# One-hot behind the ranks, ScalarE copies ahead of its scaling, v of the first tile first, the last two FFN features tile by tile

### Which function is being tuned?

```python
for t in range(S):
    state = gamma * state + einsum('bhd,bhe->bhde', k[:, :, t], v[:, :, t])
    y[:, :, t] = scale * einsum('bhd,bhde->bhe', q[:, :, t], state)
x = y as rows (N, 512)
logits = x @ w_gate                      # 8 experts
e = argmax(logits); gate_w = softmax(logits)[e]
pos = rank of the token among those of its expert; kept if pos < capacity
x = gate_w * (relu(x @ w1[e]) @ w2[e])   # 512 -> 1024 -> 512, 0 if not kept
h = relu(x @ w_in)                       # 512 -> 2048
out = h * h @ w_out                      # 2048 -> 512
```

### What does the change do?

It does four things. The one-hot of tile t-1 is made in iteration t, directly behind its rank, and no longer in iteration t+1 behind the next mask; the quarter of a weight split (`split_first`) moves ahead of `keep_y`. On ScalarE `copy_rows` moves ahead of `scale_q`, `scale_q` waits only for the first piece of the constants (which now holds `sdec` too), and a one-column copy is put ahead of everything. The first loads come in another order: v of tile 0, then k of tile 0 on a semaphore of its own, then kT and q of tile 1, and only then the rest of the constants. In the feed-forward layer the `down` products of features 14 and 15 run tile by tile, both features of a tile one after the other.

```diff
@@ -45,7 +45,7 @@
 def constant_layout(B, H, S, D):
 
     C, NP = S // P, H // 2
-    sizes = [("krdec", C * H), ("causal", P), ("odec", NP * P), ("sdec", C * NP), ("ident", P), ("before", P),
+    sizes = [("krdec", C * H), ("sdec", C * NP), ("causal", P), ("odec", NP * P), ("ident", P), ("before", P),
              ("iota_e", H), ("select", H), ("token", B * C), ("pair", 2 * B * C),
              ("iota_s", 2 * P), ("iota_i", NPLAN), ("full", MORE)]
     at, place = 0, {}
@@ -241,6 +241,7 @@
         q_scaled = sem("q_scaled")
         kq_landed = [sem(f"kq_landed{i}") for i in range(3)]
         kv_landed = [sem(f"kv_landed{i}") for i in range(3)]
+        first_k_landed = sem("first_k_landed")
         v_scaled = sem("v_scaled")
         scores_ready = sem("scores_ready")
         masked = sem("masked")
@@ -352,13 +353,15 @@
 
             load_kq(0)
             sp.dma_start(cst[:, 0:first], consts[:, 0:first]).then_inc(causal_landed, 16)
-            load_kv(0)
+            sp.dma_start(v_rows[0], tiles_in[0:P, 3 * BANK:4 * BANK]).then_inc(kv_landed[0], 16)
+            sp.dma_start(k_rows[0], tiles_in[0:P, 2 * BANK:3 * BANK]).then_inc(first_k_landed, 16)
+            load_kq(1)
             sp.dma_start(cst[:, first:], consts[:, first:]).then_inc(const_landed, 16)
             sp.dma_start(wg[:, :, :].rearrange("p k e -> p (k e)"), w_gate).then_inc(const_landed, 16)
             sp.dma_start(cap_i[:, :], capacity).then_inc(const_landed, 16)
-            for t in (1, 2):
-                load_kq(t)
-                load_kv(t)
+            load_kv(1)
+            load_kq(2)
+            load_kv(2)
             sp.wait_ge(const_ready, 1)
             sp.dma_start(slot_token.rearrange("(p r) o -> p (r o)", p=P), zero_i[:, :]).then_inc(table_zero, 16)
             for t in range(NT):
@@ -495,7 +498,7 @@
             def scale_q(t):
 
                 act.wait_ge(*landed(kq_landed, t))
-                act.wait_ge(const_landed, 48)
+                act.wait_ge(causal_landed, 16)
                 if t >= 2:
                     act.wait_ge(y_ready, t - 1)
                 for r in range(NP):
@@ -529,17 +532,20 @@
             def clear(lo, hi):
                 nc.scalar.memzero(y_sorted[:, lo * BANK:hi * BANK]).then_inc(y_cleared, 1)
 
+            act.wait_ge(ones_ready, 1)
+            nc.scalar.activation(parts[:, 0:1], ones[:, 0:1], ACT.Copy)
             scale_q(1)
+            act.wait_ge(const_landed, 48)
             nc.scalar.activation(before[:, :], const("before"), ACT.Copy).then_inc(before_ready, 1)
             for t in range(NT):
                 if chunk(t):
                     copy_state(t)
                 if 2 <= t < 6:
                     load_slab(t - 2)
+                if t:
+                    copy_rows(t - 1)
                 if t and t + 1 < NT and chunk(t + 1):
                     scale_q(t + 1)
-                if t:
-                    copy_rows(t - 1)
                 if 6 <= t < 10:
 
                     j, half = (t - 6) // 2, slice(t % 2 * SLAB // 2, (t % 2 + 1) * SLAB // 2)
@@ -724,16 +730,14 @@
                     nc.vector.tensor_copy(token_i[:, :], const("token"))
                     nc.vector.tensor_copy(pair[:, :, :].rearrange("p t a -> p (t a)"), const("pair"))
                     nc.vector.tensor_scalar(picked[:, :], const("iota_e"), float(N // P), None, ALU.mult)
-                if t >= 2:
-                    hot_slots(t - 2)
                 if t:
                     choose(t - 1)
+                if 7 <= t < 11:
+                    split_first(t - 7)
                 keep_y(t)
                 if t:
                     rank_tile(t - 1)
-                if 7 <= t < 11:
-                    split_first(t - 7)
-            hot_slots(NT - 2)
+                    hot_slots(t - 1)
             choose(NT - 1)
             rank_tile(NT - 1)
             hot_slots(NT - 1)
@@ -951,6 +955,8 @@
 
             def add_state(t):
 
+                if t == 0:
+                    pe.wait_ge(first_k_landed, 16)
                 for r, hp, lo, hi in heads():
                     done = nc.tensor.matmul(ps_state[lo:hi, r, :], k_rows[t % 3][:, r * P + lo:r * P + hi],
                                             v_dec[t % 2][:, r * P + lo:r * P + hi],
@@ -1089,17 +1095,31 @@
                             pe.wait_ge(acc_out[t], g + 1)
                         tt = slice(t * P, (t + 1) * P)
                         done = passes(ps_acc[t], (h_hi[:, f % 4, tt], h_lo[:, f % 4, tt]),
-                                      (w_hi[:, slot_w, w], w_lo[:, slot_w, w]), f == 0, f == FT - 1)
-                        if f == FT - 1 and t < TT - 1:
-                            done.then_inc(acc_ready, 1)
+                                      (w_hi[:, slot_w, w], w_lo[:, slot_w, w]), f == 0, False)
                     done.then_inc(f_down_done, 1)
 
+                def down_tiles():
+
+                    for t in range(TT):
+                        for f in (FT - 2, FT - 1):
+                            if t == 0:
+                                pe.wait_ge(f_h_ready, g * FT + f + 2)
+                            slot_w = (f // 4 * 2 + 1) % RING
+                            w = slice((f % 4) * BANK, (f % 4 + 1) * BANK)
+                            tt = slice(t * P, (t + 1) * P)
+                            done = passes(ps_acc[t], (h_hi[:, f % 4, tt], h_lo[:, f % 4, tt]),
+                                          (w_hi[:, slot_w, w], w_lo[:, slot_w, w]), False, f == FT - 1)
+                            if t == TT - 1:
+                                done.then_inc(f_down_done, 1)
+                            elif f == FT - 1:
+                                done.then_inc(acc_ready, 1)
+
                 LAG = 2
-                for f in range(FT + LAG):
-                    if f < FT:
-                        up(f)
+                for f in range(FT):
+                    up(f)
                     if f >= LAG:
                         down(f - LAG)
+                down_tiles()
 
 
 # ---- launch: numpy lays the arrays out; one core ----
```

### Where does the old version spend its time?

One profiled execution on the slowest core, in us unless ns is written; L12 is line 12 of the kernel. 1 busy time (PEld: TensorE's weight loads), 2 busy tenths in 40 slices (PEclk: granted clock), 3 DMA queues, 4 the chain that ended last, 5 costly groups with the idle time before them and its releaser, 6 DMA issues.

```text
span 556.8 us, 8851 instructions
## 1 busy us (share of the span) xinstructions
PE 507.2 (91%) x3089; PEld 437.2 (79%) x3089; DVE 286.2 (51%) x518; ACT 271.1 (49%) x425; POOL 134.0 (24%) x126
## 2 busy tenths in 40 slices
PE   4877775599999999999979999999999999999992
PEld 4665664499999999999968888888888888888881
DVE  2445455678868868877883234363333363343111
ACT  2434454565676676766763344363435354443210
POOL 1223331211011011012852122233212125222212
PEclk9889896599999999999999999999999999999997
DMA  8889611256557467476555312244242226000001
GB/s 302 284 266 314 197 58 40 88 214 265 197 217 264 165 250 264 151 264 236 113 189 211 121 78 75 98 127 152 75 151 75 75 80 221 0 0 0 0 0 75
DMA packets 21010, 82.86 MB, mean 149 GB/s; under 512 B 6912, under 2 KB 7168, under 8 KB 13824
## 3 DMA queue, kind: packets, MB, share of 16 engines
q1 hardware_dynamic: 17248, 70.54, 36.4%
q0 software_dynamic: 3168, 7.89, 3.7%
q10 hardware_dynamic: 576, 4.19, 2.2%
HBM read 76.25 MB, written 6.36 MB: 148 GB/s over the span
## 4 chain that ended last, share of the span: by engine, by line
PE 82%; POOL 4%; DVE 4%; issue 4%; DMA 3%; SPq 1%; ACT 1%; POOLq 0%; ACTq 0%
PE ps L314 45%; PE ps L334 16%; PE ps L336 8%; POOL records L466 3%; PE ps L947 2%; DVE relu L683 2%; PE ps L938 2%; PE ps L930 2%; DMA y_sorted<-tiles_in 1%; PE ps L972 1%; PE ps L1031 1%; PE ps L955 1%; PE ps L966 1%; DMA x_all<-x_rows 1%; DMA slot_rows<-x_all,row_block 1%
## 5 line engine op out<-in xcount | busy, mean ns | idle before, releaser
L314 PE MATMUL ps<-w_hi,h_split 128*128 128x512 f32 x384 | 125.3, 390 | 1.1 <-DVE h_split L886 1.1
L667 DVE TENSOR_TENSOR w_lo<-stage,w_hi 128x2048 fp32r<-128x2048 f32 x46 | 104.6, 2290 | 38.3 <-ACT w_hi L527 38.3
L314 PE MATMUL ps<-x_split,w_hi 128*128 128x512 f32 x384 | 118.4, 389 | 2.0 <-DVE x_split L872 2.0
L527 ACT ACTIVATE w_hi<-stage 128x2048 fp32r<-128x2048 f32 x54 | 102.2, 1909 | 13.3 <-PE ps L314 13.3
L886 DVE TENSOR_TENSOR h_split<-square,h_split 128x512 fp32r<-128x512 f32 x48 | 35.4, 743 | 134.7 <-POOL square L479 134.7
L479 POOL TENSOR_TENSOR square<-relu 128x512 f32<-128x512 f32 x48 | 57.9, 1210 | 176.6 <-ACT relu L633 175.9
L633 ACT ACTIVATE relu<-ps 128x512 f32<-128x512 f32 x48 | 28.7, 598 | 132.0 <-PE ps L314 132.0
L334 PE MATMUL ps<-x_split,w_hi 128*128 128x464 f32 x256 | 85.5, 387 | 1.3 <-DVE x_split L795 1.3
L314 PEld LDWEIGHTS ps<-x_split,w_hi 128*128 128x128 f32 x384 | 72.0, 188 | 17.3 <-DVE x_split L872 2.3
L314 PEld LDWEIGHTS ps<-w_hi,h_split 128*128 128x128 f32 x384 | 72.1, 188 | 16.7 <-issue 1.9
L334 PE MATMUL ps<-h_split,w_hi 128*128 128x464 f32 x256 | 83.9, 380 | 0.0
(11 more groups left out here) (122 smaller groups left out, 524.0 us busy)
## 6 DMA issues: line engine op xcount, KB each, us to landing
stage<-slabs SPq DMA_DIRECT2D x52, 1024.0 KB, 4.8
y_sorted<-tiles_in SPq DMA_DIRECT2D x22, 512.0 KB, 7.3
stage<-slabs ACTq DMA_DIRECT2D x4, 1024.0 KB, 8.7
x_all<-x_rows SPq DMA_DIRECT2D x12, 256.0 KB, 4.3
cst<-consts SPq DMA_DIRECT2D x1, 561.0 KB, 5.7
y_sorted<-tiles_in SPq DMA_DIRECT2D x2, 256.0 KB, 4.8
slot_rows<-x_all,row_block POOLq DMA_INDIRECT x18, 4.5
row_next<-slot_token SPq DMA_DIRECT2D x16, 0.5 KB, 2.4
```

The lines of the kernel that those rows point to most:

```text
L314: done = nc.tensor.matmul(out_ap, w[a], x[b], start=first and n == 0, stop=last and n == 2)
L527: return nc.scalar.activation(w_hi[:, j, :], stage[:, j, :], ACT.Copy)
L667: nc.vector.tensor_tensor(w_lo[:, j, :], stage[:, j, :], w_hi[:, j, :].bitcast(F32), ALU.subtract).then_inc(split_done, 1)
```

### How fast was the old version?

| | before |
|---|---|
| median of 3 runs | 553.89 us (553.81 to 558.65) |
| profiled execution | 558.65 us, its span 556.8 us |
| TensorE matmul (PE) busy | 507.2 us, 91% |
| VectorE (DVE) busy | 286.2 us, 51% |
| ScalarE (ACT) busy | 271.1 us, 49% |
| GpSimd (POOL) busy | 134.0 us, 24% |
| attention | 0 to about 97 us |
| experts | about 97 to 250 us |
| feed-forward layer | about 290 to the end |

### Did it help?

Change in run time: -3.2%.

The changed kernel takes 538.45 us (median of 4 runs, 536.17 to 540.99) against 556.27 us (4 runs, 553.81 to 559.15) in the same comparison: ratio 0.968, 95% interval 0.960 to 0.976. The prediction was 537 us, 532 to 543.

A forecast was written before the change was run, and what follows sets the result against it. In attention TensorE was taken to set the pace, but only once VectorE let it go. From 553.9 us, less 17 (one-hot wait), 1.5 (start) and 2.5 (end), plus 4 (loads, clock): about 537 us, range 532 to 543.

The forecast's parts named there:

- TensorE waits 17.3 us over 11 tiles before the one-hot product: Attention stage: making the one-hot an iteration earlier, behind the ranks, removes TensorE's whole wait before its product, 17 us.
- ScalarE must copy the router parts before it scales q: Attention stage: ScalarE must be free for the parts copy at once, so its 1.28 us of scaling may not stand ahead.
- The start gives 1.5 us: Kernel start: table load leaves the path, v lands ahead of k, tile 1's k and q ahead of large constants: 1.5 us.
- The end gives 2.5 us: Kernel end: evacuations spread tile by tile, last row store about 0.8 us behind the last product, near 546.6: 2.5 us.
- The loads take back 3 us: Attention loads: some 19 MB at 283 GB/s take 68 us, where the new pace wants near 65; 3 us given back.
- Lower clock takes 1 us: Stretches of lower clock: 1 us of the gain given back.

### Why was the prediction right?

The main cause of the gain is the order of one 0.34 us instruction on VectorE. Before, the one-hot stood behind the mask of the new tile, which waits for that tile's scores, and TensorE stood idle 1.65 us in each of ten tiles and 0.7 us behind the last, 17.3 us in all; the change takes the ten away. With only the one-hot put back in the changed kernel these 17.3 us return and the time is 552.02 us, ratio 0.993 (0.989 to 0.996) to the kernel before, where the full change has 0.968 (0.960 to 0.976).

Between the two profiles the time went like this: up to the scores of tile 2, 1.7 us; from there to those of tile 11, 15.1 us (nine of the ten waits, and 4.5 us of lower clock in the profile before, less a new stall of 4.4 us); to the end of attention 3.5 us (the tenth wait, and a stretch of lower clock before); in the experts and the feed-forward layer 0.6 us; behind the last product 1.7 us. Together 22.6 us, of which the medians show 17.8.

Point by point, of what the prediction said:

- *TensorE waits 17.3 us over 11 tiles before the one-hot product, and the whole of it goes, 17 us.* The mechanism was right, and the size nearly: 17.3 us became 0.7, so 16.6 went. The 17.3 us are ten waits of 1.65 us and one of 0.7 behind the last tile, which the new order can't take away. The pace is 5.14 us in place of 6.86. The stretches in which TensorE is the limit are now full: its products are busy 10.00 of 10 us in several windows.
- *ScalarE must copy the router parts before it scales q.* Right, as far as rows show it: with VectorE's order changed alone in the kernel before, the copy stands behind the scaling, the pace is 5.65 us, 0.5 us a tile worse, and the time 547.87 us, ratio 0.983 (0.977 to 0.990).
- *The start gives 1.5 us, as a table load leaves the path and v, kT and q land earlier.* Near in size, but in part by luck: the scores of tile 2 begin 1.7 us earlier, yet those of tile 1 only 0.7 us (11.69 for 12.37). The other 1.0 us falls between the two, where the kernel before waits 0.6 us for the copy of the router parts. Six profiles of kernels with the new start have the scores of tile 2 anywhere between 15.72 and 17.63 us, so a term of this size is within their spread. The table load left the path (it runs at 0.85 us, while nothing has landed). Its 1.28 us is in both traces; the Trainium skill, page "ScalarE: Activation LUTs", section "What ACT_TABLE_LOAD costs", has about 1283 ns for the load, and the traces agree. kT and q of tile 1 landed only at 9.6 us, so that this part gave less than its place in the order suggests.
- *The end gives 2.5 us, the last store going 0.8 us behind the end of the last product.* The mechanism was right, the term too large: it goes 1.96 us behind the last product's start, and with the old order of the last two features 3.70, so 1.74 us (one run). The last evacuation ended at 525.71 and GpSimd issued at 526.49; these 0.8 us from evacuation to issue were left out.
- *The loads take back 3 us, since at 283 GB/s the inputs are there only at 68 us.* A stall came, of 4.4 us (9.15 us between the scores of tiles 6 and 7, where 4.78 us is the distance without it): 3.5 us of waits, and 0.9 us that goes with a lower clock behind them. But this step's reason failed: 283 GB/s was what the slower kernel asked for in that stretch, and no ceiling. The new one moved 345 GB/s over 30 us, and the scores of tile 11 began at 66.38. The stall is a local pile-up, where weight slabs, inputs and row stores meet at 387 GB/s. The Trainium skill, page "DMA: Bandwidth & Descriptors", section "Specifications", gives a limit of about 358 GB/s per core to memory, half of what two cores share; 345 over 30 us lies near it and the 387 of a 9 us window above it, both with stores counted, so for this kernel, which runs on one core, 358 is no ceiling.
- *Lower clock takes 1 us.* In the balance this was the reverse: in the profile before, three of nine tiles had some 3 us each at a granted clock of 0.50 (1.2 GHz) and cost 1.5 us more each; in the one after, the only such stretch before the end of attention is the one behind the stall, with 0.9 us. TensorE had been idle 1.65 us in every tile before those stretches, but with the same idle times in the kernel with the one-hot put back only one of nine tiles was so long. Whether the waits bring the lower clock is open; no run isolates it.

Is the stall worth anything? Not by moving loads alone. With two of the four slabs loaded four iterations later (in 8 and 9 in place of 4 and 5) the stall left tile 6 and a wait of 5.26 us appeared before tile 11 (540.43 us, ratio 0.969, 0.963 to 0.976). With these two slabs in the last two iterations no tile waited, but a row store took 12.38 us, the last copy waited 3.33 us for its buffer, and the first gather for the store of that copy (539.79 us, ratio 0.970, 0.963 to 0.978). With four row buffers ScalarE's wait for stores was gone, v came later still, and a second gap, of 8.3 us, appeared before tile 11 (541.55 us, ratio 0.973, 0.965 to 0.981). So in the changed kernel the DMAs hold the stage at tile 6, where they moved 387 GB/s and were busy throughout. Why stores and loads land so late about the later gaps is open: the DMAs moved only 80 to 179 GB/s there. Late slabs together with four row buffers were not tried, nor fewer bytes.

The one-hot's wait taken 0.4 us too large, the end 0.8 us too large and the stall 1.4 us too small made the forecast too low; the start taken 0.2 us too small and 1 us given back for the clock made it too high. The sum also starts from 553.9 us, and the median of before in the comparison was 556.27, so a gain of 16.9 us was forecast and 17.8 measured. That the small misses cancel so nearly is luck. The 1.45 us between 537 and 538.45 us is less than the runs of one kernel differ, so the total says nothing on these small terms; the traces do.

### What carries over to other kernels?

In an engine that runs its instructions in the order of the program, ask of each short instruction what the one ahead of it waits for: a result that is ready, but stands behind a wait for the consumer's own new output, costs the consumer that whole round trip, in every iteration. Fix the orders of all engines on that path together, since the next one takes over part of the wait (here 0.5 of 1.65 us a tile, had ScalarE kept its order). And when a stage gets faster, add up the bytes that it must move in its new time: a rate read from the slower kernel may be its demand and no limit, as the 283 GB/s here were, where the faster one moved 345.

### What did the runs show of the hardware that was not expected?

- The latency of a store under load: a 256 KB store of x rows landed 4.3 us after issue in the median before, 7.7 us after the change, and the one beside the late slabs took 12.38 us. The Trainium skill, page "DMA: Bandwidth & Descriptors", section "Queues, rings and completion order", says that each DMA engine takes turns between the queues that have work for it; slabs on ScalarE's queue slowing stores on SyncE's fit that, and no run here isolates it. It can't be the whole: with four row buffers a store issued between 60 and 64 us took 10.2 us, while no slab was under way and the DMAs moved 80 GB/s.
- With the slabs last, 60 to 70 us showed DMA engines 0.91 busy at only 141 GB/s. A busy share near one is thus no sign of the full rate; the changed kernel moved 345 GB/s over the 30 us in which the share was 1.01. With four row buffers it was 1.07 at 80 GB/s. The window with the slabs last:

```profile
60.00:70.00 10.00, 9.39 (x130) 7.84 (x128) 6.43 (x25) 4.19 (x12) 3.00 (x3) 1.00 0.91 141
```

- TensorE's clock in a stage with short waits: in the kernel before, TensorE was idle from 19.54 to 21.19 us and busy from then on, and the granted clock was 0.50 (1.2 GHz) from about 23.2 to 26.5 us. Most other tiles with the same idle time kept the full 2.4 GHz.
